# Copies of turned tiles issued earlier in the attention, and a reordered passage from the SoLU layer into the routed experts

### Which function is being tuned?

```python
# attention, 4 batches x 8 heads, 1152 keys of 64; neighbouring queries averaged
q_pool = q.reshape(B, H, S // 2, 2, D).mean(axis=3)
attn = softmax(q_pool @ k.T / sqrt(D)) ; x = attn @ v          # 2304 rows of 512
# SoLU layer
h = x @ w_in; solu = h * softmax(h)
x = layernorm(solu) * g_ln @ w_out                             # 512 -> 1024 -> 512
# one of 8 experts for each row
logits = normalise(x) @ normalise(expert_emb).T / tau
expert = argmax(logits); gate = softmax(logits)[expert]
out[row] = gate * (relu(x @ w1[expert]) @ w2[expert])          # 512 -> 1024 -> 512
```

### What was edited?

In the attention, VectorE copies its half of the turned tile before it merges maxima and inverts totals of a batch, and ScalarE takes the exponentials `raises` after its own copies. In the SoLU layer's end, `down(late)` no longer waits for the copy of the rows before (tile 16 writes another bank), the split of the last tile's first half stands ahead of four dots, and `late_dot(0)` stands behind the ranking. The unread products fall from 16 to 8. The index products (`find_tokens`) move from ahead of the first expert tile into its middle; the low part of the first gathered rows is made before `token_pick`; the softmax shift of the gates goes behind the second tile's low part, and `weigh` behind the third's.

```diff
@@ attention, VectorE
                         lowest(at, s, 1)
+                    if i is not None:
+                        copy_turned(i)
                     if s == 0 and 1 <= at <= pairs:
                         invert_totals(at - 1, len(batches) - 1)
...
-                    if i is not None:
-                        copy_turned(i)
@@ attention, ScalarE
                         exponentials(at, s, 1)
-                        for b, (first, end) in enumerate(batches):
-                            if s == end - 1:
-                                act.wait_ge(merge_steps, 2 * (len(batches) * at + b) + 2)
-                                nc.scalar.activation(raises..., below..., ACT.Exp).then_inc(raises_done, 1)
...
                     if has_rest(at, s):
                         copy_rest(at, s)
+                    if at < pairs:
+                        for b, (first, end) in enumerate(batches):
+                            if s == end - 1:
+                                act.wait_ge(merge_steps, 2 * (len(batches) * at + b) + 2)
+                                nc.scalar.activation(raises..., below..., ACT.Exp).then_inc(raises_done, 1)
@@ TensorE, SoLU and routing
-                if half == 0 and m >= 1:
+                if half == 0 and m >= 1 and m != late:
                     pe.wait_ge(rows_out, m - 1 if m == last else m)
...
-            late_dot(0)
             pe.wait_ge(routed, late)
             pe.wait_ge(spots_ready, 1)
             rank_tiles(early, late)
+            late_dot(0)
@@ TensorE, experts
+            def find_tokens():
+                pe.wait_ge(tokens_picked, 1)
+                for m in range(tiles):
+                    done = nc.tensor.matmul(slot_ps, row_pick[:, m, :], token_pick[:, m, :, :], start=(m == 0),
+                                            stop=(m == last))
+                done.then_inc(slots_done, 1)
...  (in up_e)
+                        if t == 0 and n == 0 and b == in_blocks // 2 - 1:
+                            find_tokens()
...
-            for i in range(16):
+            for i in range(8):
                 nc.tensor.matmul(he_ps[:, 0, :], w_split[...], w_split[...], start=True, stop=True)
             turn_x(0)
-            pe.wait_ge(tokens_picked, 1)
-            (the same 18 products)
@@ VectorE, last SoLU tile
-            dots(due, due + 4)
             low_y(last, 0)
-            dots(due + 4, due + 7)
+            dots(due, due + 4)
             low_y(last, 1)
-            dots(due + 7, due + 8)
+            dots(due + 4, due + 8)
@@ VectorE, experts
             (tile_pick)
+            low_x(0)
             (token_pick)
...
             low_first(0)
-            low_x(0)
             (ids, source_rows, experts of tiles, target_rows)
-            shift_logits()
+            norms_of_rows()
...
             low_x(1)
+            shift_logits()
             low_first(1)
             low_h(0)
...
-            weigh()
             for t in range(1, slot_tiles):
                 if t + 1 < slot_tiles:
                     low_x(t + 1)
                 if t == 1:
+                    weigh()
                     low_h(t)
```

More of the change, by code:

```diff
@@ L856, in _ @@
                         exponentials(at, s, 1)
-                        for b, (first, end) in enumerate(batches):
-                            if s == end - 1:
-                                act.wait_ge(merge_steps, 2 * (len(batches) * at + b) + 2)
-                                nc.scalar.activation(raises[:, at % 2, first:end, :], below[:, at % 2, first:end, :],
-                                                     ACT.Exp).then_inc(raises_done, 1)
                     if at == 0 and s == 1:
@@ L871, in _ @@
                         copy_rest(at, s)
+                    if at < pairs:
+                        for b, (first, end) in enumerate(batches):
+                            if s == end - 1:
+                                act.wait_ge(merge_steps, 2 * (len(batches) * at + b) + 2)
+                                nc.scalar.activation(raises[:, at % 2, first:end, :], below[:, at % 2, first:end, :],
+                                                     ACT.Exp).then_inc(raises_done, 1)
                     if (at, s) in x_high_slots:
@@ L1567, in _ @@
             due = dots_due(last)
+            low_y(last, 0)
             dots(due, due + 4)
-            low_y(last, 0)
-            dots(due + 4, due + 7)
             low_y(last, 1)
-            dots(due + 7, due + 8)
+            dots(due + 4, due + 8)
             def low_first(c):
@@ L1633, in _, with low_x @@
                                          rank[:].unsqueeze(2).broadcast_to(wide), ALU.is_equal))
+            def low_x(t):
+                dve.wait_ge(xe_hi_done, t + 1)
+                nc.vector.tensor_tensor(x_lo[:, 0, :], x_ps, x_hi[:, 0, :].bitcast(F32),
+                                        ALU.subtract).then_inc(xe_lo_done, 1)
+            low_x(0)
             for i in range(2):
@@ L1637, in _, with norms_of_rows @@
             done.then_inc(tokens_picked, 1)
-            def shift_logits():
+            def norms_of_rows():
                 dve.wait_ge(powered, 1)
@@ L1647, in shift_logits @@
                 then(nc.vector.tensor_tensor(norms, norms, inv[:, 0:tiles], ALU.mult))
+            def shift_logits():
                 across = [P, tiles, experts]
```

### What does the profiler show before the change?

How to read it: one execution, slowest core, us unless ns; L and a number is a source line. 1 busy time by engine, 2 the same in 40 slices (tenths; PEclk the granted TensorE clock), 3 DMA queues, 4 the chain that set the end, 5 groups by cost and what they waited for, 6 DMA issues and landing times.

```text
span 1032.5 us, 23441 instructions
## 1 busy us (share of the span) xinstructions
PE 1004.2 (97%) x8119; PEld 708.0 (69%) x8119; DVE 715.7 (69%) x1527; ACT 605.1 (59%) x1357; POOL 383.8 (37%) x435
## 2 busy tenths in 40 slices
PE   8899999999999999999999999988999999999996
PEld 5455555555555555556888888876788888888885
DVE  5888888888888888867599998988757415133111
ACT  5777777777788778754833444354567425244221
POOL 3656555666555555671221222151032111111101
PEclk9999999999999999999999999998999999999999
DMA  5533333233333333222300000053766714211100
GB/s 134 128 90 89 77 83 85 78 89 90 78 72 90 82 90 88 74 84 82 103 22 21 22 25 27 21 194 121 261 224 200 283 43 141 97 42 33 42 22 1
DMA packets 97515, 93.64 MB, mean 91 GB/s; under 512 B 49966, under 2 KB 70446, under 8 KB 97264
## 3 DMA queue, kind: packets, MB, share of 16 engines
q1 hardware_dynamic: 92176, 80.20, 26.3%
q0 software_dynamic: 4000, 11.28, 3.3%
q10 hardware_dynamic: 1216, 0.59, 0.2%
HBM read 74.73 MB, written 11.27 MB: 83 GB/s over the span
## 4 chain that ended last, share of the span: by engine, by line
PE 51%; DVE 1%; issue 0%; ACT 0%; POOL 0%; DVEq 0%; POOLq 0%; ACTq 0%
PE wide_ps L892 10%; PE wide_ps L893 10%; PE wide_ps L894 10%; PE o_ps L892 5%; PE o_ps L894 5%; PE o_ps L893 5%; PE t_ps L1364 2%; PE t_ps L1256 1%; PE wide_ps L1331 1%; PE wide_ps L1381 1%; DVE junk L1465 1%; DVE x_lo L1671 0%; DVE y_lo L1495 0%; ACT x_hi L1878 0%; POOL out L1188 0%
## 5 line engine op out<-in xcount | busy, mean ns | idle before, releaser
L391 POOL TENSOR_SCALAR probs<-probs,raises,recips 128x576 f32<-128x576 f32 x272 | 221.8, 830 | 175.5 <-DVE recips L664 175.5
L637 DVE TENSOR_REDUCE lows<-wide_ps 128x1 f32<-128x576 f32 x288 | 205.1, 752 | 57.7 <-PE wide_ps L523 54.8
L810 ACT ACTIVATE probs<-wide_ps,lows 128x576 f32<-128x576 f32 x272 | 199.0, 736 | 77.3 <-DVE lows L637 76.2
L523 PE MATMUL wide_ps<-kt,qt 64*128 64x288 f32 x1024 | 161.8, 431 | 4.6 <-ACT probs L810 3.4
L523 PEld LDWEIGHTS wide_ps<-kt,qt 64*128 64x128 f32 x1024 | 87.1, 186 | 107.6 <-ACT probs L810 88.1
L562 PE MATMUL pv_ps<-pt,values 128*64 128x512 f32 x576 | 155.4, 618 | 0.4 <-DVE x_t L729 0.2
L1188 POOL DMA_INDIRECT out<-junk,target_rows x25 | 29.5, 1178 | 255.5 <-ACT junk L1903 255.2
L477 PE MATMUL t_ps<-ident,probs 64*128 64x64 f32 x2178 | 118.4, 225 | 3.3 <-ACT pt L805 3.0
L477 PEld LDWEIGHTS t_ps<-ident,probs 64*128 64x128 f32 x2178 | 104.4, 139 | 15.9 <-DVE pt L671 10.8
L671 DVE COPY pt<-t_ps 128x512 f32<-128x512 f32 x144 | 98.7, 685 | 11.7 <-PE t_ps L477 11.6
L1727 DVE TENSOR_TENSOR y_lo<-t_ps,y_hi 128x512 fp32r<-128x512 f32 x50 | 32.2, 685 | 94.4 <-ACT y_hi L1896 94.4
(11 more groups left out here) (294 smaller groups left out, 2093.7 us busy)
## 6 DMA issues: line engine op xcount, KB each, us to landing
w_raw_e<-in_moe_w SPq DMA_DIRECT2D x60, 512.0 KB, 5.5
k_raw<-in_k SPq DMA_DIRECT2D x32, 256.0 KB, 2.7
q_raw<-in_q SPq DMA_DIRECT2D x30, 256.0 KB, 3.4
qt<-qx SPq DMA_DIRECT2D x60, 128.0 KB, 2.4
token_rows<-x_rows SPq DMA_DIRECT2D x18, 256.0 KB, 2.0
values<-in_v SPq DMA_DIRECT2D x32, 128.0 KB, 2.7
values<-in_v SPq DMA_DIRECT2D x64, 64.0 KB, 2.6
w_raw<-in_moe_w_in SPq DMA_DIRECT2D x4, 512.0 KB, 6.6
```

Source lines behind the costliest of these rows:

```text
L391: nc.gpsimd.tensor_scalar(where, where, raises[:, par, s, c:c + 1], recips[:, par, s:s + 1], ALU.mult, ALU.mult).then_inc(norm_done if c e ...
L523: last = nc.tensor.matmul(s_ps[c][:, u, 0:part], qt[par][rows(u), s, :], kt[par][rows(u), int(s > full), columns(c)], start=True, stop=True)
L637: nc.vector.tensor_reduce(lows[:, g % 2, s, c:c + 1], s_ps[c][:, :, 0:part], AX.XY, ALU.max, negate=True).then_inc(low_done[c], 1)
L810: nc.scalar.activation(two_halves(probs(g, s)[:])[:, :, columns(c)], s_ps[c][:, :, 0:part], ACT.Exp, bias=lows[:, g % 2, s, c:c + 1], scal ...
```

### What were the times without the change?

| what | before |
|---|---|
| median time | 1035.59 us |
| profiled execution: time, span | 1034.44 us, 1032.5 us |
| busy: TensorE, VectorE, ScalarE, GpSimd | 97%, 69%, 59%, 37% |
| TensorE busy in 50 to 300 us, in 300 to 560 us | 246.70 of 250, 257.29 of 260 us |
| TensorE busy in 650 to 700 us, in 700 to 740 us | 45.17 of 50, 36.82 of 40 us |
| granted clock 699 to 702, 702 to 705, 705 to 708 us | 0.50, 0.50, 0.98 |
| moved by DMA 699 to 702, 702 to 705 us | 87, 3 GB/s |
| TensorE busy in 900 to 1033 us | 124.28 of 133 us |

### What did the forecast say?

TensorE was taken to bound the kernel nearly everywhere, so only its waits could gain: 1.5 + 1.2 + 1.2 + 0.5 + 0.9 = 5.3 us, giving 1030.3 us, range 1027.0 to 1034.0.

### Did it help?

About level: a run takes 0.16% less time than it did.

The kernel after took 1034.39 us (median of 22 runs, 1032.71 to 1036.96), the kernel before 1035.95 us beside it (22 runs). The ratio is 0.9984 with a 95% interval of 0.9978 to 0.9990: faster, by 1.6 us, where 5.3 us were forecast. On another chip the same two gave 0.9993 (0.9983 to 1.0002), which is not told apart from no change.

The account below looks back on a forecast made before the run.

Parts of the forecast that it names:

- the one on the attention: Attention: earlier copies remove TensorE's waits for the copied halves, 3.0 and 0.2 us; 1.5 us taken, of 0 to 4.
- The end of the SoLU layer: SoLU layer's end: tile 16's product no longer waits 1.3 us for the rows before; 1.2 us kept through the routing.
- The first expert tile: First expert tile: eight fewer unread products free 3.4 us; after costs in and before the tile, 1.2 us is left.
- the way on: Before the first expert tile: passing through the high and low part leaves the tile starting about 2.8 us earlier, not 3.4.
- The gates' work later: Second and third expert tiles: low parts no longer wait for the gates' shift, 0.5 us, or the weighing, 0.9 us.
- The way to the other side: Routing: half clock lasts into the second expert tile, 7.6 us, and raises delay the attention: 1038 us; chance of slower 0.04.

### Why was the prediction wrong?

The direction was right, the size was not: 5.3 us were forecast, 1.6 us came.

**The main cause is a collision at the attention's end that the forecast did not look for.** The copies that now come earlier bring VectorE's two scalings of the last pair's last tile and GpSimd's first weight subtraction to the same moment. The scalings took 3.39 us instead of 1.53 us, TensorE idled 3.1 us, and then worked some 3 us at half clock. With GpSimd made to wait for the scalings the kernel went from 1034.12 to 1030.14 us on one chip, 0.9993 and 0.9953 of the kernel before. On another chip it took 1031.18 us, 0.9949 of the kernel before.

**The step that failed is the one on the attention.** The forecast took 1.5 us of gain there, from the copied halves that TensorE no longer waits for, and set no cost against it: "The merged maxima and raises come later, but GpSimd, which needs them, is only 37% busy." It took GpSimd as a consumer with time to spare and never as an engine that slows VectorE, and a busy share says nothing on that. The cost that stood at nothing in the sum measured 3.3 us by the starts of the last copies of attention rows. With the attention's part alone the kernel took 0.9993 of before (0.7 us faster, not told apart from none); with GpSimd's wait besides 0.9964, 3.7 us. So the term was too large as the kernel stands, and less than half the size once the collision is gone. It was too small because it was sized from the waits in one profile, 3.2 us, and that profile had few of them: over twelve pairs of heads 4 waits for ScalarE's copies and 333.9 us, where an execution of the kernel after with the old order in the attention had 8 and took 336.3 us. With the new order it was 333.1 to 333.5 us each time.

**The end of the SoLU layer, 1.2 us forecast** for a wait of 1.3 us that goes and a gain that is kept. The wait for the rows before tile 16 did go. But the ranking behind it needs VectorE's routing, which did not come earlier: TensorE waited 1.2 us for it, new. With this part undone, in the kernel with GpSimd's wait, the first gathered rows were turned 0.1 us later, counted from tile 16. So next to nothing of the term shows in the profiles; the medians of these runs are too near to each other to say more.

**The first expert tile, 1.2 us forecast**: 3.4 us from eight fewer unread products, less what the way on, the index products and a few products at half clock cost. That the unread products run at half clock on the path to this tile was right, but eight fewer brought the first gathered rows forward by 2.5 us, not 3.4, and the stretch through the routing by 2.0 us. From the first gathered rows to the second it took 9.7 to 10.9 us in all these kernels, 7.8 before: 1.9 to 3.1 us longer, where the forecast allowed 2.2 us (0.6 for the way on, 0.6 for the index products, 1.0 for the clock). Half clock over the first products of the tile came in some executions only: in the profile of the kernel after it lasted to about 710 us, in another execution of the same code only to about 703 us, and there the stretch was 1.5 us shorter (58.16 for 59.68 us). The tile that starts earlier also reaches the second gather before its rows have landed, a wait of 0.3 to 1.3 us that was not forecast. Of the 2.4 us forecast for the SoLU end and this tile together, 0.4 us is left at the second rows in the profile of the kernel after, 0.6 us with GpSimd's wait, and 1.9 us in the execution where the clock came back early.

**The gates' work later, 0.5 and 0.9 us forecast.** The third tile's wait of 0.9 us is gone and the second tile's is 0.8 us instead of 1.2. From the second gathered rows to the fourth it took 20.6 us instead of 22.15 us, 1.5 us for the 1.4 forecast. This part was not run alone.

Together the routing and SoLU parts were forecast at 3.8 us. Without the attention's part the kernel was 0.9978 of before, 2.3 us (1.3 to 3.2). So it is chance that the kernel after with GpSimd's wait, by the ratios 4.9 and 5.3 us below the kernel before, comes out at the 5.3 us of the forecast: the attention's part gives more than its term there, 3.7 for 1.5 us, and the rest less, 2.3 for 3.8 us.

**The way to the other side** was named as a half clock going on through the first tile, with later raises. The clock did go on, for part of it; no harm of the raises shows, the pairs were even. What came near to undoing the change was neither.

### What carries over to other kernels?

When an engine's work is moved forward, list what runs at the same time on the others at the seams, the last iteration and the stage behind it, and not only what waits for what: here two independent operations met that nothing ordered. An operation that lasts two or three times its usual duration, with no wait recorded, was the sign here. If one of the two is off the critical path, a wait for the other's completion is cheap: one line brought 3 to 4 us here, and nothing where there was no collision.

### What did the runs show of the hardware?

VectorE's scaling of 128x576 float32 from SBUF to SBUF took 0.56 us at best, and 2.59 us when it began behind a GpSimd subtraction of 128x1024 with two SBUF inputs that takes 2.35 to 2.56 us: it ended about 0.3 us behind that one. VectorE's copies from PSUM, also beside these subtractions, kept their 0.68 us. Small VectorE operations with two SBUF inputs stretched from 0.16 us to 1.21 us in the mean of one group, beside GpSimd's scalings. By the Trainium skill, "SBUF — State Buffer", section "Who interferes with whom", VectorE and GpSimd share one pair of SBUF ports, which the first to start holds for its whole instruction if VectorE's operation has two SBUF inputs or runs in a two-port mode, and an operation with at most one SBUF input, outside those modes, does not need it. The trace agrees in all three cases, for the scaling under the condition that it runs in a two-port mode, which no run here shows. That the ports are what stretched them is argued from this agreement; the experiment shows only that keeping them apart in time brings the two scalings back to 1.36 us together.

TensorE's granted clock fell to half after a gap of 3.1 us in the attention, and in the routing after waits of 1.2 and 0.7 us among short products, but not after a single wait of 1.06 us in the attention. It came back at different times in executions of one code: it fell at 696 us in two of them and was back at about 710 us in one, at 703 us in the other. With the gaps filled by unread products it stayed at full, 2.4 GHz, in two of three profiles.
